# Attention with deeper loads, and token rows turned by a DMA transpose instead of TensorE

## The chip, the cores and the metric

The kernel runs on one core of one Trainium2 chip. The metric is device time in microseconds (us): the median of several executions of the whole program. The engines are TensorE (PE; PEld is its weight load, which overlaps the matmuls), VectorE (DVE), ScalarE (ACT), GpSimd (POOL) and SyncE (SP), which here only issues DMAs. Each engine runs its instructions in program order and waits on semaphores.

## What is computed

Three stages follow each other on 3072 tokens of width 512.

```python
# 1: chunked attention, B=4, H=8, S=768, head width 64; 24 chunks of 32 queries
for c in range(nc):                      # keys: 8 memory, 16 left, 32 own, 8 right
    scores = scale * q_c @ k_full.T
    a = softmax(scores)
    out[:, :, c_start:c_end] = a @ v_full
# 2: mixture of experts, 8 experts, the best two for each token
noisy_logits = x @ w_gate + log1p(exp(x @ w_noise)) * noise
h = relu(x[mask] @ w1[e]);  out[mask] += weight * (h @ w2[e])     # 512 -> 1024 -> 512
# 3: maxout
h = maximum(maximum(x @ w1, x @ w2), x @ w3);  return h @ w_out    # 512 -> 768 -> 512
```

All of it is float32. The large products of stages 2 and 3 split each operand into a high part (float32r) and a low part (the rest), and take three matmuls for each product (`mm3`).

## The kernel before

**Attention** goes over 24 tiles `u` of 128 tokens, six to a batch. For each tile SP loads `qs` (queries), `kS` (172 key columns a head pair, `KW`) and `vS`, each into one of two buffers. GpSimd spreads `qs` into `qD` (`spread`), waiting on one semaphore for queries and keys together; TensorE makes scores (`score`), turns the probabilities (`probs_t`), turns the tile of attention before (`xa_t`), takes the gate logits of the one before that (`gate`), and multiplies by v (`pvs`). VectorE takes the maximum, subtracts, copies half of the turned probabilities and normalizes (`norm`, which writes `xa`). ScalarE takes the exponential (`exps`), and copies the other half (`low`) and the turned tile (`xta_copy`). SP stores `xa` to `x_dram`. On SP's queue the order in an iteration is the load of q and k for tile u+2 (after `scores` of tile u), the load of v for u+1 (after `pv` of u-1) and the store of tile u-1 (after `normed`).

**Routing** ranks the tokens by expert and makes a table `tokidx` of the token in each row of up to 55 tiles of 128 rows (53 of them real with these inputs). `r_done` says that the table is there; a list of small VectorE steps after it (L842 to L853, until `r_tiles`) makes the schedule of the weights.

**Experts** go over the tiles `t`. GpSimd gathers 128 token rows by indirect DMA into `xg`, one of two buffers. TensorE turns them in four transposes into PSUM (`xg_t`, tile t+2 in the iteration of t), ScalarE rounds them to `xTH`, and VectorE makes the rest, `xTL`. In the iteration of t TensorE runs `h_t(t)` (8 transposes), `xg_t(t+2)`, `up(t+1)` (24 matmuls) and `down(t)` (24). ScalarE makes `hTH`, `xTH`, the due weights, `hs` by relu, and `ys`; VectorE makes `hTL(t)` and then `xTL(t+2)`.

**Weights** come in 76 chunks of 512 KB through the two buffers `raw`. SP loads chunk n as soon as the chunk two before is split (`w_split`). ScalarE makes the high part `wH` (`high_first` for the first 8 chunks, `high_due` in the expert loop), and GpSimd the low part `wL` (`low_part` at L390, `low_due`). The ring holds two experts of 8 chunks; 32 pairs of chunks come due in the expert loop, at most one pair a tile for most tiles. `up(1)` is the first to need all 8 chunks of expert 0; `up(0)` needs four.

Of the kernel before, what the change touches and what calls it, by code (L numbers as in the profile page):

```python
# [10 lines left out]
I32 = mybir.dt.int32  # L11
ACT = mybir.ActivationFunctionType
# [4 lines left out]
P = 128  # L17
# [6 lines left out]
D = H * DH  # L24
# [3 lines left out]
KW = (CPT - 1) * STEP + KEYS  # L28
# [28 lines left out]
def build(nc, qT, kW, vW, wgn, noise, weights, out):  # L57
    x_dram = nc.dram_tensor("x_rows", (N, D), F32, kind="Internal").ap()
    y_dram = nc.dram_tensor("y_rows", (ROWS, D), F32, kind="Internal").ap()

    with ExitStack() as ctx:
# [9 lines left out]


# [35 lines left out]
        rden = sb("rden", [P, H], F32, sc)  # L108
        iota_rm = sb("iota_rm", [P, SPREADS * RS, TOPK * U], F16, sc)
# [20 lines left out]
        cmpT = [sb(f"cmpT{i}", [P, T, NE], F32, sc) for i in range(3)]  # L130
        et = sb("et", [P, T], F32, sc)
        et_i = sb("et_i", [P, T], I32, sc)
        m_s = sb("m_s", [P, 8, U], F32, sc)
        small = sb("small", [P, 8, NE], F32, sc)
        small_i = sb("small_i", [P, 2, NE], I32, sc)
        pairs_i = sb("pairs_i", [P, 2, 2], I32, sc)
# [3 lines left out]
        xg = [sb(f"xg{i}", [P, D], F32, sc) for i in range(2)]  # L140
# [8 lines left out]
        g_more = [sb(f"g_more{i}", [P, D], F32, sc) for i in range(4)]  # L149
        sc.close()  # L150
# [38 lines left out]
        XG_ps = ps("XG_ps", [P, DK, P], sc)  # L189
# [15 lines left out]
        ld_kq = [sem(f"ld_kq{i}") for i in range(2)]  # L205
        ld_v = [sem(f"ld_v{i}") for i in range(2)]
# [31 lines left out]
        w_landed = [sem(f"w_landed{i}") for i in range(2)]  # L238
        w_high = sem("w_high")
# [5 lines left out]
        xg_T = sem("xg_T")  # L245
# [32 lines left out]
        @block.sync  # L278
        def _(sp):
            def load_kq(u, j, first=False):  # L280
                if not first:
                    sp.wait_ge(scores, u - 1)
                sp.dma_start(qs[j][:], qT[bass.ds(u, 1)].rearrange("o p a b c -> (o p) a b c")).then_inc(ld_kq[j], 16)
                sp.dma_start(kS[j][:], kW[bass.ds(u, 1)].rearrange("o p a b -> (o p) a b")).then_inc(ld_kq[j], 16)

            def load_v(u, j, first=False):
                if not first:
                    sp.wait_ge(pv, u - 1)
                sp.dma_start(vS[j][:], vW[bass.ds(u, 1)].rearrange("o p a b c d -> (o p) a b c d")).then_inc(ld_v[j], 16)
# [5 lines left out]
            load_kq(0, 0, True)  # L295
            load_kq(1, 1, True)
            load_v(0, 0, True)
            load_v(1, 1, True)
            sp.dma_start(wg[:], wgn).then_inc(ld_const, 16)
            sp.dma_start(noise_s, noise).then_inc(ld_const, 16)  # L300
            load_kq(2, 0)
            with sp.Fori(0, U // 2 - 2) as i:
                for j in range(2):
                    u = 2 * i + 1 + j
                    load_kq(u + 2, (1 + j) % 2)
                    load_v(u + 1, j)
                    store_x(u - 1, j)
            load_kq(U - 1, 1)
            load_v(U - 2, 0)
            store_x(U - 4, 0)  # L310
            load_v(U - 1, 1)

            def load_w(n, r, j, first=False):
                if not first:
                    sp.wait_ge(w_split, n - 1)
                sp.dma_start(raw[j][:], weights[bass.ds(n, 1)].rearrange("o p c -> (o p) c")).then_inc(w_landed[j], 16)

            load_w(0, 0, 0, True)
            load_w(1, 0, 1, True)
            for u in range(U - 3, U):  # L320
                store_x(u, u % 2)
            with sp.Fori(0, NCH // 2 - 1) as i:
                for j in range(2):
                    load_w(2 * i + 2 + j, i + 1, j)
# [15 lines left out]
        def _(pool):  # L340
# [12 lines left out]
            def spread(u, r, j, first=False):  # L353

                pool.wait_ge(ld_kq[j], 32 * (r + 1))
                if not first:
                    pool.wait_ge(scores, u - 1)
                apart()
                for h in range(2):
                    pool.tensor_scalar(qD[j][64 * h:64 * h + 64, :, :, h, :], qs[j][64 * h:64 * h + 64], 1.0, 0.0,  # L360
# [4 lines left out]
            spread(0, 0, 0, True)  # L365
            spread(1, 0, 1, True)
# [10 lines left out]
            with pool.Fori(0, SPREADS) as i:  # L377
                for j in range(2):
                    spread(2 * i + 2 + j, i + 1, j)
                    wide, rows = ((iota_tm, TS), (iota_rm, RS))[j]  # L380
                    pool.tensor_copy(wide[:, bass.ds(i * rows, rows), :],
                                     numbers[:, bass.ds(i * rows, rows)].unsqueeze(2).to_broadcast([P, rows, TOPK * U])
# [3 lines left out]
            def low_part(n, j, at):  # L386
# [4 lines left out]
                                   ALU.subtract).then_inc(w_split, 1)  # L391

# [9 lines left out]
            def gather(t, r, j, first=False):  # L402
                if not first:
                    pool.wait_ge(xg_landed[j], 16 * r)
                    pool.wait_ge(xg_T, t - 1)
# [8 lines left out]
            def low_due(t):  # L414

                start = pool.value_load(pieces_i[0:1, bass.ds(t, 1)], min_val=EP, max_val=POOL_CH // PC)
                end = pool.value_load(pieces_i[0:1, bass.ds(t + 1, 1)], min_val=EP, max_val=POOL_CH // PC)
                with pool.If(start < end):
                    with pool.Fori(start, end) as piece:
                        for j in range(PC):  # L420
                            low_part(PC * piece + j, j, (PC * piece) % (RING // CH) * CH + j * CH)
# [17 lines left out]
            for j in range(2):  # L439
                pool.wait_ge(xg_landed[j], 16 * ((T + 1 - j) // 2))  # L440
            pool.wait_ge(xg_T, T)
# [31 lines left out]
        def _(act):  # L473
# [16 lines left out]
            def high_first(n):  # L490
                act.wait_ge(w_landed[n % 2], 16 * (n // 2 + 1))
# [8 lines left out]
            xta_copy(0, 0, True)  # L500
            exps(2, 0)
            low(2, 0)
            xta_copy(1, 1, True)
            exps(3, 1)
# [9 lines left out]
            xta_copy(U - 2, 0)  # L514
            xta_copy(U - 1, 1)

# [34 lines left out]
            def xTH_copy(t, j, first=False):  # L551
                act.wait_ge(xg_T, t + 1)
                if not first:
                    act.wait_ge(l1_done, t - 1)
                act.copy(xTH[j][:], XG_ps[:]).then_inc(xTH_ready, 1)
# [6 lines left out]
            def high_due(t):  # L562

                start = act.value_load(pieces_i[0:1, bass.ds(t, 1)], min_val=EP, max_val=POOL_CH // PC)
                end = act.value_load(pieces_i[0:1, bass.ds(t + 1, 1)], min_val=EP, max_val=POOL_CH // PC)
                with act.If(start < end):
                    with act.Fori(start, end) as piece:

                        free = act.value_load(free_i[0:1].rearrange("p e q -> p (e q)")[:, bass.ds(piece - EP, 1)],
                                              min_val=1, max_val=T + 1)  # L570
                        act.wait_ge(tiles_done, free)
                        for j in range(PC):
                            act.wait_ge(w_landed[j], 16 * (piece + 1))

                            act.sem_inc(act_waited, 1)
                            act.copy(wH[:, bass.ds((PC * piece) % (RING // CH) * CH + j * CH, CH)],  # L576
# [22 lines left out]
            act.dma_start(y_dram[SURE * P:ROWS, :], x_dram[0:ROWS - SURE * P, :]).then_inc(y_filled, 16)  # L599
# [80 lines left out]
        def _(dve):  # L680
# [22 lines left out]
            def norm(u, r, j, first=False):  # L703
# [6 lines left out]
                if not first:  # L710
                    dve.wait_ge(x_stored[j], 16 * r)
# [137 lines left out]
            step(ts(pieces_i[:, 0:1], iota_t[:, 0:1], float(EP), None, ALU.add))  # L849
            step(ts(pieces_i[:, 1:], et[:], float(EP), None, ALU.add))  # L850
# [5 lines left out]

            def xT_low(t, j):
                dve.wait_ge(xTH_ready, t + 1)
                dve.tensor_tensor(xTL[j][:], XG_ps[:], xTH[j][:].bitcast(F32), ALU.subtract).then_inc(xTL_ready, 1)
# [4 lines left out]

            xT_low(0, 0)
            xT_low(1, 1)
            for j in range(2):
# [57 lines left out]
            def split_rest(n0, n1):  # L925

                for n in range(n0, n1):
                    at = slice(n * CH % RING, n * CH % RING + CH)
                    dve.wait_ge(w_landed[n % 2], 16 * (n // 2 + 1))
# [26 lines left out]
        def _(pe):  # L956
# [7 lines left out]
            def score(u, r, j, first=False):  # L964
                pe.wait_ge(ld_kq[j], 32 * (r + 1))
                pe.wait_ge(q_spread, 2 * u + 2)
                if not first:
                    pe.wait_ge(shifted, u - 1)
                for hp in range(HP):
                    for k in range(CPT):  # L970
                        c, g = divmod(k, 2)
                        last = mm(S_ps[j][64 * c:64 * c + 64, 2 * hp + g, :], qD[j][:, hp, k],
                                  kS[j][:, hp, k * STEP:k * STEP + KEYS],
# [334 lines left out]
```

## Time and profile before

| | |
|---|---|
| device time, median of 3 runs | 1249.18 us (1248.2 to 1250.06) |
| profiled execution: its own time, its span | 1250.7 us, 1249.0 us |
| granted TensorE clock, mean | 0.989 of full |
| busy: PE, PEld | 1209.7 us (97%), 1018.2 us (82%) |
| busy: DVE, ACT, POOL | 339.9 us, 355.1 us, 326.3 us (26 to 28%) |
| attention, until the last gate logits | to about 120 us |
| routing, until the first expert matmul | 120 to 158 us |
| experts, until the last product | 158 to 817 us |
| last stage | 817 to 1249 us |

The span runs from the first to the last instruction. A busy PE in this table is one with a matmul somewhere in its pipeline. Times of a stretch are from the start of the span.

### The profile page before, as it was taken

How to read it: one execution, taken by the hardware profiler on the slowest of the kernel's cores; microseconds unless marked ns; L12 is line 12 of the kernel's file. 1: busy time of each engine (PE TensorE's matmuls, PEld its weight loads, DVE VectorE, ACT ScalarE, POOL GpSimd, SP SyncE). 2: the span in 40 equal slices, each digit the busy share in tenths (PEclk: the TensorE clock that was granted, in tenths of full speed). 3: DMA queues.
4: the chain of work that ended last, by engine and by line, in shares of the span. 5: the costliest groups of instructions: out<-in, count | busy, mean ns of one | idle time of the engine just before them, and what ended most of it. 6: DMA issues, size and time to landing. Idle time of an engine off the chain costs nothing.

```text
span 1249.0 us, 22781 instructions
## 1 busy us (share of the span) xinstructions
PE 1209.7 (97%) x7291; PEld 1018.2 (82%) x7292; DVE 339.9 (27%) x519; ACT 355.1 (28%) x487; POOL 326.3 (26%) x329
## 2 busy tenths in 40 slices
PE   7997899999999999999999999979999999999998
PEld 7986878888888888888888888778888888888887
DVE  5777821111111111111111111134441314232120
ACT  2434143243332332433323333312111111111111
POOL 4332254034251340431423405233030201110000
PEclk9999799999999999999999999999999999999999
DMA  8997236133232241331523314332120111110001
GB/s 272 313 317 254 70 119 208 42 109 109 76 120 74 85 133 34 109 117 34 146 81 109 109 43 118 93 110 61 43 67 35 51 51 34 60 36 18 24 1 68
DMA packets 44468, 123.35 MB, mean 99 GB/s; under 512 B 5808, under 2 KB 5936, under 8 KB 44400
## 3 DMA queue, kind: packets, MB, share of 16 engines
q1 hardware_dynamic: 28512, 80.10, 19.8%
q0 software_dynamic: 8240, 27.01, 8.0%
q10 hardware_dynamic: 7680, 15.73, 3.3%
q8 instruction: 27, 0.44, 0.2%
q14 instruction: 9, 0.07, 0.0%
HBM read 96.34 MB, written 28.31 MB: 100 GB/s over the span
## 4 chain that ended last, share of the span: by engine, by line
PE 90%; DVE 3%; DMA 3%; issue 1%; POOL 1%; SPq 1%; ACT 1%; POOLq 0%; ACTq 0%; DVEq 0%
PE A_ps L1067 8%; PE A_ps L1068 8%; PE A_ps L1069 8%; PE Y_ps L1067 8%; PE H_ps L1067 8%; PE Y_ps L1069 8%; PE H_ps L1069 8%; PE Y_ps L1068 8%; PE H_ps L1068 8%; PE HT_ps L1101 4%; DMA kS<-kW 3%; PE XG_ps L1076 2%; PE C_ps L1069 1%; PE X_ps L1069 1%; PE C_ps L1068 1%; PE X_ps L1068 1%
## 5 line engine op out<-in xcount | busy, mean ns | idle before, releaser
L390 POOL TENSOR_TENSOR wL<-raw,wH 128x1024 f32 (+1 forms) x68 | 162.2, 2406 | 242.6 <-ACT wH L576 239.3
L863 DVE TENSOR_TENSOR hTL<-HT_ps,hTH 128x1024 fp32r<-128x1024 f32 x55 | 67.4, 1225 | 562.6 <-ACT hTH L560 562.6
L1067 PE MATMUL A_ps<-x2TH,wH 128*128 128x512 f32 (+1 forms) x456 | 176.4, 387 | 1.4 <-DVE x2TL L897 1.4
L1069 PE MATMUL A_ps<-x2TH,wL 128*128 128x512 f32 (+1 forms) x456 | 174.4, 382 | 0.0
L1068 PE MATMUL A_ps<-x2TL,wH 128*128 128x512 f32 (+1 forms) x456 | 174.4, 382 | 0.0
L1067 PE MATMUL H_ps<-wH,xTH 128*128 (+1 forms) x424 | 171.5, 404 | 0.4 <-issue 0.4
L1067 PE MATMUL Y_ps<-wH,hTH 128*128 (+1 forms) x424 | 167.8, 396 | 2.6 <-DVE hTL L863 2.6
L1069 PE MATMUL Y_ps<-wH,hTL 128*128 (+1 forms) x424 | 166.8, 393 | 0.0
L1069 PE MATMUL H_ps<-wH,xTL 128*128 (+1 forms) x424 | 166.2, 392 | 0.0
L1068 PE MATMUL Y_ps<-wL,hTH 128*128 (+1 forms) x424 | 165.1, 389 | 0.0
L1068 PE MATMUL H_ps<-wL,xTH 128*128 (+1 forms) x424 | 164.8, 389 | 0.0
L1067 PEld LDWEIGHTS A_ps<-x2TH,wH 128*128 128x128 f32 x456 | 85.6, 188 | 19.5 <-DVE x2TL L897 1.6
L1069 PEld LDWEIGHTS A_ps<-x2TH,wL 128*128 128x128 f32 x456 | 85.6, 188 | 18.7
L1068 PEld LDWEIGHTS A_ps<-x2TL,wH 128*128 128x128 f32 x456 | 85.6, 188 | 17.7
L538 ACT COPY ys<-Y_ps 128x512 f32<-128x512 f32 x53 | 31.1, 587 | 241.5 <-PE Y_ps L1069 241.5
L1067 PEld LDWEIGHTS Y_ps<-wH,hTH 128*128 128x128 f32 x424 | 80.1, 189 | 18.8 <-issue 2.8
L1069 PEld LDWEIGHTS Y_ps<-wH,hTL 128*128 128x128 f32 x424 | 79.9, 188 | 18.7
L1069 PEld LDWEIGHTS H_ps<-wH,xTL 128*128 128x128 f32 x424 | 79.6, 188 | 18.5
L1068 PEld LDWEIGHTS Y_ps<-wL,hTH 128*128 128x128 f32 x424 | 80.0, 189 | 17.8
L1068 PEld LDWEIGHTS H_ps<-wL,xTH 128*128 128x128 f32 x424 | 79.8, 188 | 15.6
L1067 PEld LDWEIGHTS H_ps<-wH,xTH 128*128 128x128 f32 x424 | 79.8, 188 | 14.8 <-issue 0.6
L532 ACT ACTIVATE hs<-H_ps 128x1024 f32<-128x1024 f32 x54 | 55.5, 1028 | 100.7 <-PE H_ps L1069 99.8
(183 smaller groups left out, 1457.9 us busy)
## 6 DMA issues: line engine op xcount, KB each, us to landing
raw<-weights SPq DMA_DIRECT2D x76, 512.0 KB, 3.5
y_rows<-ys ACTq DMA_DIRECT2D x53, 256.0 KB, 2.7
vS<-vW SPq DMA_DIRECT2D x24, 520.0 KB, 5.1
kS<-kW SPq DMA_DIRECT2D x24, 344.0 KB, 4.7
qs<-qT SPq DMA_DIRECT2D x24, 256.0 KB, 3.7
x_rows<-xa SPq DMA_DIRECT2D x24, 256.0 KB, 4.5
out<-raw SPq DMA_DIRECT2D x24, 256.0 KB, 2.0
y_rows<-x_rows ACTq DMA_DIRECT2D x1, 1792.0 KB, 8.3
```

The costliest lines, as they stand in the source:

```text
L390: pool.tensor_tensor(wL[:, bass.ds(at, CH)], raw[j][:], wH[:, bass.ds(at, CH)].bitcast(F32), ALU.subtract).then_inc(w_split, 1)
L532: act.activation(hs[:], H_ps[:], ACT.Relu).then_inc(h_ready, 1)
L538: act.copy(ys[j][:], Y_ps[j][:]).then_inc(y_ready, 1)
L863: dve.tensor_tensor(hTL[:], HT_ps[:], hTH[:].bitcast(F32), ALU.subtract).then_inc(hTL_ready, 1)
L1067: mm(out_, xH, wH_, start=first, stop=False)
L1068: mm(out_, xH, wL_, start=False, stop=False)
L1069: return mm(out_, xL, wH_, start=False, stop=last)
L1076: last = tr(XG_ps[:, k, :], xg[j][:, k * P:(k + 1) * P], ident[:])
L1101: last = tr(HT_ps[:, k, :], hs[:, k * P:(k + 1) * P], ident[:])
```

## The change

Four things change.

- **Loads of attention.** q and v get four buffers (`NB`) and are loaded three tiles ahead. k is loaded once for each batch (892 columns, `KL`) into one of two buffers, the first batch in three pieces and the others in two halves. q has a semaphore of its own. The loops over tiles on SP, PE and GpSimd are written out.
- **Planes.** ScalarE copies `xa` into `xp`, the 16-bit low halves of all 512 numbers and then the high halves (`planes`), and `x_dram` holds these.
- **Turning of gathered rows.** SP issues a DMA transpose of the gathered 1024 16-bit columns from `xg` to `xTp`, VectorE joins the planes into `xc` (`x_join`), and `xTH` and `xTL` are made from `xc` instead of PSUM. TensorE's `xg_t` goes away.
- **Loads of weights.** SP loads the first 6 chunks and the last 2. GpSimd issues the other 68, each just after its `low_part` of the chunk two before.

Some small arrays move. The rows that fill unused rows of `y_dram` come from the weights instead of `x_dram`. The core of the diff:

```diff
+KL = (NT * CPT - 1) * STEP + KEYS
+KT = [0] + [(i * CPT - 1) * STEP + KEYS for i in (1, 3, NT)]
+NB = 4
...
+            def load_q(u):
+                if u >= NB:
+                    sp.wait_ge(q_spread, 2 * (u - NB) + 2)
+                sp.dma_start(qs[u % NB][:], qT[u]).then_inc(ld_q[u % NB], 16)
+            def load_v(u):
+                if u >= NB:
+                    sp.wait_ge(pv, u - NB + 1)
+                sp.dma_start(vS[u % NB][:], vW[u]).then_inc(ld_v[u % NB], 16)
...
             def store_x(u, j):
-                sp.wait_ge(normed, u + 1)
-                sp.dma_start(x_dram[bass.ds(u * P, P), :], xa[j][:]).then_inc(x_stored[j], 16)
+                sp.wait_ge(x_planes, u + 1)
+                sp.dma_start(x_dram[bass.ds(u * P, P), :], xp[j][:].rearrange("p two c -> p (two c)")).then_inc(x_stored[j], 16)
...
+            load_q(0)
+            load_k_first(0)
+            load_q(1)
+            load_v(0)
+            load_k_first(1)
+            load_v(1)
             sp.dma_start(wg[:], wgn).then_inc(ld_const, 16)
+            load_q(2)
+            load_v(2)
+            load_k_first(2)
             sp.dma_start(noise_s, noise).then_inc(ld_const, 16)
+            for u in range(U):
+                if u + 3 < U:
+                    load_q(u + 3)
+                    load_v(u + 3)
+                if u % NT in (1, 2) and u // NT + 1 < B:
+                    load_k(u // NT + 1, u % NT - 1)
+                if 1 <= u < U - 2:
+                    store_x(u - 1, (u - 1) % 2)
...
+            def transpose_x(t, r, j, first=False):
+                sp.wait_ge(xg_landed[j], 16 * (r + 1))
+                sp.sem_inc(sp_waited, 1)
+                if not first:
+                    sp.wait_ge(x_joined, t - 1)
+                sp.sem_inc(sp_waited, 1)
+                sp.dma_start_transpose(out=xTp[j][:], in_=xg[j][:]).then_inc(xT_landed[j], 16)
...
             def low_part(n, j, at):
                 pool.tensor_tensor(wL[:, bass.ds(at, CH)], raw[j][:], wH[:, bass.ds(at, CH)].bitcast(F32),
                                    ALU.subtract).then_inc(w_split, 1)
+                pool.wait_ge(w_split, n + 1)
+                apart()
+                pool.dma_start(raw[j][:], weights[bass.ds(n + 2, 1)].rearrange("o p c -> (o p) c")
+                               ).then_inc(w_landed[j], 16)
...
             def gather(t, r, j, first=False):
                 if not first:
                     pool.wait_ge(xg_landed[j], 16 * r)
-                    pool.wait_ge(xg_T, t - 1)
+                    pool.wait_ge(xT_landed[j], 16 * r)
...
+            def planes(u, r, j, first=False):
+                act.wait_ge(normed, u + 1)
+                if not first:
+                    act.wait_ge(x_stored[j], 16 * r)
+                act.copy(xp[j][:],
+                         xa[j][:].bitcast(U16).rearrange("p (c two) -> p two c", two=2)).then_inc(x_planes, 1)
...
                     xta_copy(u - 1, j)
+                    planes(u - 1, i + 1, j)
                     exps(u + 1, j)
...
             def norm(u, r, j, first=False):
-                    dve.wait_ge(x_stored[j], 16 * r)
+                    dve.wait_ge(x_planes, u - 1)
...
+            def x_join(t, r, j):
+                dve.wait_ge(xT_landed[j], 16 * (r + 1))
+                dve.wait_ge(xTL_ready, t)
+                dve.tensor_copy(xc[:].bitcast(U16).rearrange("p k (c two) -> p two k c", two=2),
+                                xTp[j][:].rearrange("p (two k) c -> p two k c", two=2)).then_inc(x_joined, 1)
...
+            x_join(0, 0, 0)
             xT_low(0, 0)
+            x_join(1, 0, 1)
             xT_low(1, 1)
+            x_join(2, 1, 0)
...
                     hT_low(t)
                     xT_low(t + 2, j)
+                    x_join(t + 3, i + 1 + j, 1 - j)
...
-            xg_t(0, 0, 0, True)
-            keep_warm(HT_ps[:, 1, :], 10)
+            keep_warm(HT_ps[:, 1, :], 60)
...
                     h_t(t)
-                    xg_t(t + 2, i + 2, j)
                     up(t + 1, (1 + j) % 2)
                     down(t, j)
```

## Rows read from the trace of the kernel before

**Rows 1.** DMA share of the span in 40 slices, on the page.
```profile
DMA  8997236133232241331523314332120111110001
```

**Rows 2.** The chain that ended last, shares by engine, on the page.
```profile
PE 90%; DVE 3%; DMA 3%; issue 1%; POOL 1%; SPq 1%; ACT 1%; POOLq 0%; ACTq 0%; DVEq 0%
```

**Rows 3.** Windows: PE, PEld, DVE, ACT, POOL busy, clock, DMA share, GB/s.
```profile
22.90:109.60 86.70, 79.85 (x1524) 75.62 (x1522) 60.03 (x115) 32.22 (x57) 33.51 (x57) 0.98 0.92 310
300.00:400.00 100.00, 100.00 (x491) 83.52 (x490) 14.58 (x16) 33.11 (x41) 29.18 (x25) 1.00 0.30 92
```

**Rows 4.** DMA issues of the page: count, KB each, us to landing.
```profile
raw<-weights SPq DMA_DIRECT2D x76, 512.0 KB, 3.5
...
vS<-vW SPq DMA_DIRECT2D x24, 520.0 KB, 5.1
kS<-kW SPq DMA_DIRECT2D x24, 344.0 KB, 4.7
...
x_rows<-xa SPq DMA_DIRECT2D x24, 256.0 KB, 4.5
out<-raw SPq DMA_DIRECT2D x24, 256.0 KB, 2.0
...
xg<-x_rows,ix POOLq DMA_INDIRECT x53, 4.4
```

**Rows 5.** Timeline of attention: start, length, engine, line, tile, idle before.
```profile
22.94 0.66 PE L983 MATMUL T_ps<-ident,pr 128*128 128x128 f32 x4
...
60.77 0.66 PE L983 MATMUL T_ps<-ident,pr 128*128 128x128 f32 x4
...
63.64 0.63 ACT L476 ACTIVATE pr<-pr 128x512 f32<-128x512 f32 x1 [1.04 <-DVE pr L694]
...
64.84 0.66 PE L983 MATMUL T_ps<-ident,pr 128*128 128x128 f32 x4
...
68.39 1.06 PEld L972 LDWEIGHTS S_ps<-kS,qD 128*64 128x64 f32 x32 [0.67 <-POOL qD L360]
```

**Rows 6.** The chain that ended last in attention: start, length, what.
```profile
70.45 5.01 DMA kS<-kW
...
109.58 0.60 PE T_ps L983 x4
```

**Rows 7.** The same chain in the expert stage.
```profile
781.20 0.87 PE HT_ps L1101 x8
782.08 0.44 PE XG_ps L1076 x4
...
793.52 0.87 PE HT_ps L1101 x8
```

**Rows 8.** Groups by line: busy us, mean ns, idle before and its releaser.
```profile
L390 POOL TENSOR_TENSOR wL<-raw,wH 128x1024 f32 (+1 forms) x68 | 162.2, 2406 | 242.6 <-ACT wH L576 239.3 <-ACT wH L492 3.3
...
L863 DVE TENSOR_TENSOR hTL<-HT_ps,hTH 128x1024 fp32r<-128x1024 f32 x55 | 67.4, 1225 | 562.6 <-ACT hTH L560 562.6
L576 ACT CAST wH<-raw 128x1024 f32 x64 | 64.0, 1047 | 39.2 <-issue 39.2
...
L555 ACT CAST xTH<-XG_ps 128x512 fp32r<-128x512 f32 x55 | 32.6, 592 | 20.9 <-PE XG_ps L1076 20.9
```

**Rows 9.** Timeline from the end of routing into the expert stage.
```profile
147.29 1.19 POOL L398 DMA_INDIRECT xg<-x_rows,tokidx  x1 [38.04 <-DVE tokidx L836]
...
149.47 5.22 DVE L846 TENSOR_SCALAR cmpT<-cmpT 128x440 f32<-128x440 f32 x1
...
156.87 0.68 DVE L859 TENSOR_TENSOR xTL<-XG_ps,xTH 128x512 fp32r<-128x512 f32 x1
...
158.05 0.19 PEld L1067 LDWEIGHTS H_ps<-wH,xTH 128*128 128x128 f32 x1
...
160.46 4.78 POOL L390 TENSOR_TENSOR wL<-raw,wH 128x1024 fp32r<-128x1024 f32 x2 [3.27 <-ACT wH L492]
...
166.88 0.19 PEld L1067 LDWEIGHTS H_ps<-wH,xTH 128*128 128x128 f32 x1 [0.59 <-issue]
```

More of the change, by code:

```diff
@@ L11 @@
 I32 = mybir.dt.int32
+U16 = mybir.dt.uint16
 ACT = mybir.ActivationFunctionType
@@ L69, in ps @@
             return scope.enter_context(nc.psum_tensor(name, shape, F32))
+        sc = ExitStack()
+        sb("under_high_slot_0", [P, W], F32, sc)
+        kB = [sb(f"kB{i}", [P, HP, KL], F32, sc) for i in range(2)]
+        sb("under_low_slot_0", [P, 2 * W - 2 * HP * KL], F32, sc)
+        vS = [sb(f"vS{i}", [P, HP, 2, 2, VC], F32, sc) for i in range(NB)]
+        qs = [sb(f"qs{i}", [P, HP, CPT, CHUNK], F32, sc) for i in range(NB)]
+        xp = [sb(f"xp{i}", [P, 2, D], U16, sc) for i in range(2)]
+        sc.close()
+        sc = ExitStack()
+        sb("under_slots", [P, RING + W], F32, sc)
+        cmpT = [sb(f"cmpT{i}", [P, T, NE], F32, sc) for i in range(3)]
+        et = sb("et", [P, T], F32, sc)
+        et_i = sb("et_i", [P, T], I32, sc)
+        sc.close()
         wH = sb("wH", [P, RING], F32R)
@@ L149, in build @@
         g_more = [sb(f"g_more{i}", [P, D], F32, sc) for i in range(4)]
+        xTp = [sb(f"xTp{i}", [P, 2 * DK, P], U16, sc) for i in range(2)]
+        xc = sb("xc", [P, DK, P], F32, sc)
         sc.close()
@@ L238, in build @@
         w_landed = [sem(f"w_landed{i}") for i in range(2)]
+        w_first = [sem(f"w_first{i}") for i in range(2)]
+        w_last = [sem(f"w_last{i}") for i in range(2)]
         w_high = sem("w_high")
@@ L244, in build @@
         xg_landed = [sem(f"xg_landed{i}") for i in range(2)]
-        xg_T = sem("xg_T")
+        x_planes = sem("x_planes")
+        xT_landed = [sem(f"xT_landed{i}") for i in range(2)]
+        x_joined = sem("x_joined")
+        sp_waited = sem("sp_waited")
         xTH_ready = sem("xTH_ready")
@@ L279, in _ @@
         def _(sp):
[L280 to L289, printed above, removed]
@@ L315, in load_w, with load_first @@
+            def load_first(n):
+                if n >= 2:
                     sp.wait_ge(w_split, n - 1)
-                sp.dma_start(raw[j][:], weights[bass.ds(n, 1)].rearrange("o p c -> (o p) c")).then_inc(w_landed[j], 16)
-            load_w(0, 0, 0, True)
-            load_w(1, 0, 1, True)
+                sp.dma_start(raw[n % 2][:], weights[n]).then_inc(w_first[n % 2], 16)
+            load_first(0)
+            load_first(1)
             for u in range(U - 3, U):
                 store_x(u, u % 2)
-            with sp.Fori(0, NCH // 2 - 1) as i:
-                for j in range(2):
-                    load_w(2 * i + 2 + j, i + 1, j)
+            for n in range(2, EC // 2 + 2):
+                load_first(n)
@@ L326, in store_o @@
+            transpose_x(T - 1, (T - 1) // 2, 0)
+            for n in range(POOL_CH + 2, NCH):
+                sp.wait_ge(w_split, n - 1)
+                sp.dma_start(raw[n % 2][:], weights[n]).then_inc(w_last[n % 2], 16)
             def store_o(u, j):
@@ L351, in _, with spread @@
             pool.wait_ge(const_step, 4)
-            def spread(u, r, j, first=False):
-                pool.wait_ge(ld_kq[j], 32 * (r + 1))
-                if not first:
+            def spread(u):
+                j = u % 2
+                pool.wait_ge(ld_q[u % NB], 16 * (u // NB + 1))
+                if u >= 2:
                     pool.wait_ge(scores, u - 1)
@@ L500, in _ @@
             xta_copy(0, 0, True)
+            planes(0, 0, 0, True)
             exps(2, 0)
@@ L503, in _ @@
             xta_copy(1, 1, True)
+            planes(1, 0, 1, True)
             exps(3, 1)
@@ L551, in xTH_copy @@
             def xTH_copy(t, j, first=False):
-                act.wait_ge(xg_T, t + 1)
+                act.wait_ge(x_joined, t + 1)
                 if not first:
                     act.wait_ge(l1_done, t - 1)
-                act.copy(xTH[j][:], XG_ps[:]).then_inc(xTH_ready, 1)
+                act.copy(xTH[j][:], xc[:]).then_inc(xTH_ready, 1)
             def hTH_copy(t):
@@ L1069, in mm3 @@
                 return mm(out_, xL, wH_, start=False, stop=last)
-            def xg_t(t, r, j, first=False):
-                pe.wait_ge(xg_landed[j], 16 * (r + 1))
-                if not first:
-                    pe.wait_ge(xTL_ready, t)
-                for k in range(DK):
-                    last = tr(XG_ps[:, k, :], xg[j][:, k * P:(k + 1) * P], ident[:])
-                last.then_inc(xg_T, 1)
             def up(t, j, first=False):
```

181 lines of the change are left out of this document (84 added, 97 removed).

## The prediction, made before the change was timed

> **What bounds the kernel now.** I read the slices and the chain's shares first, then windows, and then the timeline of one tile in each stage. TensorE carries 90% of the chain that ended last [rows 2]. The DMA engines are near full only in the first four slices, which is attention, and mostly at 1 to 4 tenths later [rows 1]. So the two stages have different limits.
>
> In the expert stage TensorE never stops: in 100 us it is busy for 100.00, with VectorE at 15 and GpSimd at 29 [rows 3]. A tile takes 793.52 - 781.20 = 12.32 us, and 0.44 of it is the turning of the gathered rows, exclusive of what overlaps it [rows 7]. Whatever leaves TensorE here is worth its full time; other engines cost nothing until they are late.
>
> In attention a tile takes (109.58 - 22.94) / 19 = 4.56 us [rows 5, 6], with the DMAs 92% busy at 310 GB/s [rows 3]. Where nothing is late, two neighbouring turns of probabilities lie 64.84 - 60.77 = 4.07 us apart; the next scores wait 0.67 us for GpSimd's `qD` [rows 5], and that waits for k, 5.01 us in flight [rows 6]. So attention is set by loads that are issued late, with TensorE's own 4.07 us close below.
>
> **The turning of rows.** It takes four transposes from each expert tile. Of 55, one comes ahead of `up(0)`, and the one or two next to the start and the last ones lie beside waits for weights or for ScalarE; I count 51 on the path: 51 x 0.44 = 22.4 us gained [rows 7]. What replaces them is off TensorE. A join moves 1024 16-bit columns; the nearest row is VectorE's 1.23 us for 128x1024, on an engine that waits 562.6 us for `hTH` in that stage [rows 8]. `xTH` and `xTL` keep their lengths, 0.59 [rows 8] and 0.68 us [rows 9]. A join is queued ahead of `hT_low` of the next tile, so a late transpose would block that; the cover is about 10 us of idle VectorE a tile. If a join must wait for GpSimd's pair of `low_part` (4.78 us [rows 9]), it still ends before the next `hTH`.
>
> The unknown is the time L from issue to landing of the DMA transpose of 256 KB. The shortest landing of a 256 KB DMA is 2.0 us, the gather's 4.4, the loads' under pressure 5.1 [rows 4]. Eight blocks of 128 columns one after the other, each at the shortest landing, would be 16. I take 5, as a plain transfer of that size is nearest.
>
> The rows give TensorE 0.44 us for four float32 blocks [rows 7]. The Trainium skill (VectorE: DVE Perf Modes, "The three transpose paths") gives 1309 ns for one 128x128 16-bit block by the DMA crossbar and advises TensorE where PSUM will do as destination; eight blocks in series would be 10.5 us by its figure. Whether the blocks add up, no row here shows. The rival below named "slow but hidden" is the case that such a rule leads to.
>
> What L may be: the queue in the loop is gather(t+3), behind `low_due(t-1)`; with a due pair that ends about 11 us after the head of its iteration (`hTH` 1 us, `wH` 2 x 1.05, `wL` 2 x 2.41 [rows 8], two GpSimd DMA issues of about 1.2 each, as the indirect one [rows 9]). So the gather lands some 4.5 us into the next iteration (4.4 [rows 4]), and its join must not hold up `hT_low` two iterations on: L up to about 10 is hidden. In throughput SP issues one transpose a tile, and waits for the gather into a buffer that the transpose before last must free: above the new tile time of 12.32 - 0.44 = 11.88 us it becomes the bound.
>
> **The start of the experts.** Gathers are issued at 147.29 [rows 9] and 1.5 us later. Before, `xTL(0)` was made at 156.87, when VectorE's list was through [rows 9]. With L = 5: gather 3.5 (an estimate below the 4.4 of [rows 4], as the queue is empty), transpose landed at 155.8, hidden behind that list; then join 1.23, `xTH` 0.59, `xTL` 0.68 and some 0.2 of hand-overs: `up(0)` at 159.6 instead of 158.05 [rows 9]. `up(1)` waits for chunk 7: the join of tile 1 at about 160.8, its `xTH`, then `wH` of chunks 6 and 7 to 163.4, `wL` of 6, a DMA issue of 1.2, `wL` of 7 to about 168.4, against 166.88 before [rows 9]. Loads 6 and 7 are issued by GpSimd after `wL` of 4 and 5, as early as SP did it but for 1 us. So +1.5 us. The other way: VectorE's 5.22 us step of 440 columns lasts exactly while GpSimd's pair of `low_part` runs [rows 9]; the DMA issue now splits that pair, and VectorE may be let in 2.3 us earlier: down to -1. With L = 10 the transposes of tiles 0 and 1 come in series at 160.8 and 170.8, and `up(1)` starts near 178.5: +12.
>
> **Weights.** In the loop a chunk's load is needed a tile later and lands in 3.5 us [rows 4]; GpSimd gets 64 issues of about 1.2 us in 650 us, where it is 29% busy [rows 3]: 0. If GpSimd were late, TensorE would wait for `w_split`, but an expert's eight chunks come due in its first four tiles of 6 or 7, so two tiles are spare.
>
> **Attention.** k by batch is 4 x 1.83 MB instead of 24 x 0.352, so a tile moves 1.36 MB instead of 1.41. The rate seen, 310 GB/s at 92% [rows 3], is 337 at full, and a tile's bytes take 1.36 / 0.337 = 4.04 us. TensorE wants 4.07. Both floors are the same, so no better than 0.49 a tile is to be had: 19 tiles x 0.49 = 9.3 us, and about 1 us at the start, where q no longer waits for k. What may take it back: the three-tile lead makes a long queue, and a store of x lies behind it; `planes` needs the store two before, and `exps` of the next tile is behind `planes` on ScalarE. `planes` itself is one copy of 1024 columns, 1.05 us by the nearest row [rows 8], in a gap of 1.04 us before `exps` [rows 5]: just hidden when nothing is late. The k halves of the next batch also put 0.9 MB extra, 2.7 us, into each of two tiles in six. I take 7 us of the 10, with bounds 0 (full DMAs, no gain) and 10. At the end `planes(22)` fits in the wait for the last turned tile, and x is stored some 2 us later, 15 us ahead of its first reader: 0. The last stage: 0, as the last two loads wait for the same split.
>
> **Sum.** 1250.7 - 22.4 - 7 + 1.5 = 1222.8 us for the profiled execution, which is 1.5 above the median shown; so 1221.3 for the median. I say 1221.
>
> **The rivals.**
>
> *Slow but hidden*: L between 7 and 12. The spare time of the loop hides it, but the start pays L - 5 about twice over: +12 at L = 10. 1221 + 10.5 = 1232. For it: the serial blocks. Against: 16 engines are 70% idle there [rows 3]. 0.14.
>
> *Attention gives nothing*: the DMAs are as full with four buffers as with two, or `planes` and its store take the place of the k wait. 1221 + 7 = 1228, up to 1231. For it: 92% busy. Against: 4.07 us tiles occur with the old loads. 0.13.
>
> *TensorE's sequencer shows*: `up` reads two registers before its first matmul; behind the first, unfilled turns a gap of 0.59 us in weight loads stands before H [rows 9], and in full flow the four transposes help to hide it. Without them up to 0.35 of a tile's 0.44 comes back: 51 x 0.35 = 18, so 1239; half of it likelier. Against: eight transposes still stand ahead. 0.08.
>
> *Transposes bound the experts, slower*: one mechanism, L above the tile. Each us above 11.88 costs 52 us, and the start pays 14. It decides at -29.4 + 14 + 52 (L - 11.88) = 0, L = 12.2. At L = 14, 1249.2 - 29.4 + 16 + 110 = 1346. The 16 us bound lies in it, and so would a transpose that writes two bytes at a time. Against: nothing but the plain transfers' 2 to 5 us. 0.15.
>
> *The change does next to nothing*: L near 12, 0.02.
>
> **Numbers.** The forecast itself, 1211 to 1226, has 0.48. A measurement here can tell 0.2%, 2.5 us. Faster is all but the last two: 0.83; same 0.02, slower 0.15. The range takes in the forecast, both middle rivals and most of the sequencer's: 1210 to 1241, leaving out some 0.18, nearly all above.
>
> **What would show it.** Right: `XG_ps` gone and expert tiles of 11.88 us; attention tiles near 4.2 us, with the wait of `qD` for k gone; SP's transposes landing in about 5 us; `up(1)` near the old distance from `r_done`; VectorE's wait for `xTp` nowhere ahead of a late `hTL`. Wrong: TensorE idle before `Y_ps` on `hTL`, or before `H_ps` on `xTL`, once a tile, means slow transposes; a gap before `H_ps` with "issue" means the sequencer; ScalarE waiting for `x_rows` in attention means the stores.

## The result, and the profile after

The changed kernel takes 1236.43 us (median of 4 runs, 1236.0 to 1239.21), against 1249.41 for the kernel before on the same chip (4 runs): ratio 0.9897, 95% interval 0.9881 to 0.9913. It gains 13 us; 28 were forecast. The profiled execution took 1236.56 us with a span of 1234.7 (before 1249.0), so 14.3 us of span have to be found. Here is where they lie, by first starts in both traces:

| stretch | before | after | gained | forecast |
|---|---|---|---|---|
| start to the last gate logits | 118.98 | 112.20 | 6.8 | 7 |
| to the table (`tokidx`) | 27.8 | 27.8 | 0 | 0 |
| table to the first `h_t` | 18.2 | 21.1 | -2.9 | -1.5 |
| 52 expert tiles, first `h_t` to the 53rd | 640.6 | 628.5 | 12.2 | 22.4 |
| from there to the end | 443.4 | 445.2 | -1.9 | 0 |

So attention came out near the forecast, and the expert loop gave half.

**Attention.** The windows' columns are those of [rows 3].

```profile
23.00:103.00 80.00, 75.95 (x1531) 73.50 (x1528) 60.10 (x115) 50.13 (x76) 33.52 (x57) 1.00 0.84 303
300.00:400.00 100.00, 100.00 (x464) 81.54 (x464) 24.84 (x25) 34.09 (x41) 35.14 (x33) 1.00 0.45 115
```

The DMA share fell from 0.92 to 0.84, and TensorE's busy share rose. Nineteen tiles, from the turn of probabilities at 23.16 to that at 102.60, take 4.18 us each; [rows 5, 6] gave 4.56. The timeline of one tile and the next turns:

```profile
61.46 0.66 PE L1071 MATMUL T_ps<-ident,pr 128*128 128x128 f32 x4
...
63.11 1.05 ACT L556 COPY xp<-xa 128x1024 uint16<-128x1024 uint16 x1
...
64.42 0.63 ACT L530 ACTIVATE pr<-pr 128x512 f32<-128x512 f32 x1 [0.26 <-DVE pr L764]
...
65.35 0.66 PE L1071 MATMUL T_ps<-ident,pr 128*128 128x128 f32 x4
...
66.16 0.43 SPq L321 DMA_DIRECT2D kB<-kW  x1
```

`planes` is 1.05 us and ends 0.26 us before `exps` may start: hidden. A tile in which nothing is late takes 65.35 - 61.46 = 3.89 us, less than the 4.07 that the forecast called a floor. Tiles beside the loads of k halves (one is issued at 66.16) take up to 5.8 (77.38 to 83.14), with `qD` waiting for `qs`. The two nearly cancel.

**The loop.** Landings of the DMA issues, in the columns of [rows 4]:

```profile
raw<-weights POOLq DMA_DIRECT2D x68, 512.0 KB, 4.2
...
x_rows<-xp SPq DMA_DIRECT2D x24, 256.0 KB, 3.6
...
xTp<-xg SPq DMA_TRANSPOSE x55, 3.1
...
xg<-x_rows,ix POOLq DMA_INDIRECT x53, 3.9
```

Groups by line, in the columns of [rows 8], and then one row of the chain of waits (total us, times, longest):

```profile
L442 POOL TENSOR_TENSOR wL<-raw,wH 128x1024 f32 (+1 forms) x68 | 163.8, 2408 | 229.2 <-ACT wH L645 225.5
...
L939 DVE TENSOR_TENSOR hTL<-HT_ps,hTH 128x1024 fp32r<-128x1024 f32 x55 | 67.3, 1224 | 290.9 <-ACT hTH L629 290.9
L930 DVE COPY xc<-xTp 128x1024 uint16<-128x1024 uint16 x55 | 68.4, 1243 | 197.2 <-DMA xTp<-xg 195.2
```

```profile
DVE xc L930 <- DMA xTp<-xg: 195.2, 35, 9.8
```

`XG_ps` is gone. A transpose lands in 3.1 us (forecast 5). The join's mean of 1243 ns hides two kinds: the median is 0.76 us and the longest 3.37. VectorE waits for transposes 195 us in all, and that costs nothing: TensorE stays busy for 100.00 of 100 us. So the mechanism works, and yet a tile takes 12.07 us and not 11.88. This is seen in the matmuls that the change didn't touch. Before, the first and last of the 24 matmuls of `down` in one tile, and the next `h_t`:

```profile
301.09 1.04 PE L1101 MATMUL HT_ps<-ident,hs 128*128 128x128 f32 x8
...
307.89 0.39 PE L1067 MATMUL Y_ps<-wH,hTH 128*128 x1
...
313.15 0.39 PE L1069 MATMUL Y_ps<-wH,hTL 128*128 x1
```

After, two neighbouring `h_t` and the `down` between them:

```profile
306.81 1.03 PE L1172 MATMUL HT_ps<-ident,hs 128*128 128x128 f32 x8
...
313.28 0.40 PE L1146 MATMUL Y_ps<-wH,hTH 128*128 x1
...
318.65 0.40 PE L1148 MATMUL Y_ps<-wH,hTL 128*128 x1
318.88 1.03 PE L1172 MATMUL HT_ps<-ident,hs 128*128 128x128 f32 x8
```

(313.15 - 307.89) / 23 = 0.2287 us from matmul to matmul before, (318.65 - 313.28) / 23 = 0.2335 after. The clock is 1.00 in both. 48 such steps a tile by about 4.4 ns are 0.21 us, and by 52 tiles 11 us: half of what the turning gave.

**The start of the experts**, in the order of [rows 9]:

```profile
139.66 14.49 PE L1045 MATMUL HT_ps<-ident 128*128 128x128 f32 x110
139.96 0.21 DVE L906 TENSOR_SCALAR tokidx<-G_ps 128x55 int32<-128x55 f32 x1 [2.95 <-PE G_ps L1139]
...
140.47 1.20 POOL L454 DMA_INDIRECT xg<-x_rows,tokidx  x1 [40.54 <-DVE tokidx L906]
...
142.65 2.91 DVE L916 TENSOR_SCALAR cmpT<-cmpT 128x440 f32<-128x440 f32 x1
...
147.02 2.02 DVE L920 CAST pieces_i<-et 128x55 int32<-128x55 f32 x1
...
149.50 0.75 DVE L930 COPY xc<-xTp 128x1024 uint16<-128x1024 uint16 x1
...
150.28 0.62 ACT L624 CAST xTH<-xc 128x512 fp32r<-128x512 f32 x1 [20.29 <-DVE xc L930]
...
150.93 0.69 DVE L935 TENSOR_TENSOR xTL<-xc,xTH 128x512 fp32r<-128x512 f32 x1 [0.69 <-ACT xTH L624]
...
154.01 0.48 PE L1146 MATMUL H_ps<-wH,xTH 128*128 128x512 f32 x1
```

In the kernel before, VectorE's step of 5.22 us [rows 9] stands beside this pair of `low_part`:

```profile
149.75 4.68 POOL L390 TENSOR_TENSOR wL<-raw,wH 128x1024 fp32r<-128x1024 f32 x2
```

A DMA issue now splits the pair, and the step takes 2.91 us. But a later step of 55 columns takes 2.02 us beside the second half of the pair, where 0.21 us was enough before. So from the table to the end of VectorE's list it is 9.5 us instead of 10.1, about half a microsecond less. `xTL(0)` is ready at 151.62. But `up(0)` starts only at 154.01, right after the row of 110 warming transposes, which lasts until 154.15. The change had raised `keep_warm` from 10 to 60 here, and the forecast let that pass.

**The tail.** After the 53rd `h_t` TensorE waits for `hTL` in both kernels, 3.03 us in the changed one and 2.60 us in the one before. Then the granted clock is 0.50 for a while, which is 1.2 GHz. Here are that iteration and a stretch of its `down`, in the kernel after and then in the one before:

```profile
789.48:802.11 12.63, 9.60 (x35) 7.58 (x33) 1.82 (x2) 3.14 (x4) 0.00 (x0) 0.73 0.06 21
796.40:799.70 3.30, 3.30 (x9) 2.65 (x8) 0.00 (x0) 0.00 (x0) 0.00 (x0) 0.50 0.00 0
```

```profile
805.65:816.89 11.24, 8.64 (x38) 6.96 (x37) 1.82 (x2) 3.12 (x4) 0.00 (x0) 0.85 0.07 25
813.00:816.40 3.40, 3.40 (x16) 2.80 (x15) 0.00 (x0) 0.00 (x0) 0.00 (x0) 1.00 0.02 5
```

The clock was at 0.50 for 6.8 us after and for 3.4 us before. The iteration takes 12.63 us instead of 11.24, and this is nearly all of the tail's difference: from the 53rd `h_t` to the first matmul of `A_ps` it is 28.6 us against 27.1. The runs below do not tie it to the change. The same way takes 27.4 us in the changed kernel with equal operand places (3.4 us at 0.50), and 25.5 us in the kernel before shifted by 64 bytes, where the clock stayed at 1.00 behind this wait.

### The profile page after: what moved, and what is told of

Read it like the earlier page. It is cut to its first block and busy times, and to the rows that moved or that the text cites. A ratio compares the mean times of both kernels' runs of the same rounds, so it can differ in the third digit from the quotient of the medians.

```text
span 1234.7 us, 22396 instructions
## 1 busy us (share of the span) xinstructions
PE 1201.0 (97%) x7121; PEld 1000.6 (81%) x7122; DVE 407.4 (33%) x574; ACT 379.1 (31%) x511; POOL 376.3 (30%) x397
## 5 line engine op out<-in xcount | busy, mean ns | idle before, releaser
L1147 PE MATMUL Y_ps<-wL,hTH 128*128 (+1 forms) x424 | 168.8, 398 | 0.0
L1147 PE MATMUL H_ps<-wL,xTH 128*128 (+1 forms) x424 | 167.4, 395 | 0.0
L930 DVE COPY xc<-xTp 128x1024 uint16<-128x1024 uint16 x55 | 68.4, 1243 | 197.2 <-DMA xTp<-xg 195.2
L1148 PEld LDWEIGHTS Y_ps<-wH,hTL 128*128 128x128 f32 x424 | 80.4, 190 | 19.5
L1148 PEld LDWEIGHTS H_ps<-wH,xTL 128*128 128x128 f32 x424 | 79.6, 188 | 19.5
L1146 PEld LDWEIGHTS H_ps<-wH,xTH 128*128 128x128 f32 x424 | 79.7, 188 | 17.5 <-issue 0.9
L985 DVE TENSOR_TENSOR hm<-hm,A_ps 128x512 f32<-128x512 f32 x36 | 24.8, 688 | 207.8 <-ACT hm L709 207.8
```

Of the source, the lines that this page charges most:

```text
L930: dve.tensor_copy(xc[:].bitcast(U16).rearrange("p k (c two) -> p two k c", two=2), xTp[j][:].rearrange("p (two k) c -> p two k c", two=2)) ...
L985: dve.tensor_tensor(hm[f % 2][:], hm[f % 2][:], a[:, 1], ALU.max).then_inc(max_ab, 1)
L1146: mm(out_, xH, wH_, start=first, stop=False)
L1147: mm(out_, xH, wL_, start=False, stop=False)
L1148: return mm(out_, xL, wH_, start=False, stop=last)
```

## The experiments

All ratios are to the kernel before, run on the same chip beside each version, with the 95% interval. The small arrays moved by the change (1120 bytes a partition) lie ahead of the experts' and the last stage's tiles in SBUF, so every tile of the two stages has another start. The first theory was that this start alone sets the distance of matmuls; the rival, that the loads or the DMA transposes do.

**Moving the starts of the changed kernel by 32 bytes.**

```diff
+        sb("pad", [P, 8])
-        iy = [sb(f"iy{i}", [P, TOPK], I32, sc) for i in range(2)]
+        iy_both = sb("iy", [P, 2, TOPK], I32, sc)
+        iy = [iy_both[:, i] for i in range(2)]
```

> The changed kernel with 32 bytes of padding a partition, so that xTH, xTL, hTH, hTL and the h2 tiles of group 0 start at a multiple of 64 bytes again, as in the kernel before (in the changed kernel they start 32 bytes past one). Theory A (start of the stationary operand): matmuls of the experts come 229 ns apart again instead of 233.3, a tile takes 11.85 us instead of 12.07, and the time falls by 52 x 0.22 = 11 to 12 us to about 1225 (ratio to before about 0.980). Theory B (the DMA transposes, the join or GpSimd's loads slow TensorE's reads of SBUF): the tile stays at 12.07 us and the time at 1236.

1233.0 us (1230.49 to 1233.78, 4 runs), ratio 0.9859 [0.984, 0.9877]. The distance stayed 233 ns in the experts and fell to 229 in `A_ps`. Nothing else was changed that the two stages touch, so starts matter, but a start at a multiple of 64 bytes is not the rule.

**The same with a shorter warming row.** The edit above, and:

```diff
-            keep_warm(HT_ps[:, 1, :], 60)
+            keep_warm(HT_ps[:, 1, :], 42)
```

> The same with 42 instead of 60 warming transposes ahead of the experts. In the changed kernel xTL(0) is ready at 151.6 us and the row of warming transposes ends at 153.9. If TensorE's own queue is what delays the start, up(0) starts 2.2 us earlier; up(1) waits for chunk 7, whose wH follows the join of tile 1, and keeps its place, so the time gains 0 to 1 us. Rival: all 2.2 us are gained.

1232.16 us (1231.48 to 1233.3, 4 runs), ratio 0.9856 [0.984, 0.9873]. From table to first `h_t` it took 19.5 us instead of 21.5, but the table came 2.4 later in this profiled execution, and the medians can't tell the two kernels apart. Inconclusive; it is tried again below.

**Moving the starts of the kernel before**, whose loads and turning are the old ones: 32, 64, 192 and 1088 bytes, in four kernels (`[P, 8]`, 16, 48 and 272).

```diff
+        sb("pad", [P, 8])
```

> The kernel before with 32 bytes of padding ahead of all tiles of the stages. Theory A: experts' matmuls 233.3 ns apart, the tile 12.31 + 0.22 = 12.53 us, the time up by 11 to 12 us to 1261 (ratio 1.009). Theory B: no change.

1261.28 us (1260.38 to 1261.91, 6 runs), ratio 1.0089 [1.0076, 1.0102]: an empty array makes the kernel 12 us slower. The tile takes 12.51 us, the matmuls lie 233.5 ns apart. This needs no new loads and no DMA transpose, and the rival falls.

> The kernel before with 1088 bytes of padding at the same place, which moves the tiles by nearly as much as the change does (1120 bytes) but keeps their starts at multiples of 64. Theory A: no change, 1249. Rival (it is the distance from the weights or the bank that counts): up by about 11 us, as with the change.

1237.62 us (1236.35 to 1239.69, 4 runs), ratio 0.9897 [0.9881, 0.9914]. No theory had this: an empty array gives as much as the whole change. The tile takes 12.25 us, and the last stage, from its first `A_ps` to the last matmul, 405 us instead of 412. One `down`:

```profile
306.66 0.39 PE L1068 MATMUL Y_ps<-wH,hTH 128*128 x1
...
311.87 0.40 PE L1070 MATMUL Y_ps<-wH,hTL 128*128 x1
```

(311.87 - 306.66) / 23 = 0.2265 us. The stationary tiles (`xTH`, `hTH`) now start 128 bytes into a block of 256, and so does the ring of weights, the moving operand. Three tests of that:

> The kernel before with 192 bytes of padding: the tiles start at multiples of 128 bytes, but in the other half of 256 than the weight ring does. If 128 bytes are what counts: 1237.5 and 227 ns, as b_shift1088. If the same place within 256 bytes as the weights is needed: 229 to 233 ns and about 1249 or above.

1260.42 us (1259.79 to 1262.81, 4 runs), ratio 1.0091 [1.0074, 1.0107]. `xTH` at 0 within 256, the ring at 128:

```profile
307.84 0.40 PE L1068 MATMUL Y_ps<-wH,hTH 128*128 x1
...
313.21 0.40 PE L1070 MATMUL Y_ps<-wH,hTL 128*128 x1
```

0.2335 us again.

> The kernel before with 64 bytes of padding: tiles start at 128 within 256 bytes, as the weight ring does (16512 = 64 x 256 + 128). The runs so far, by the place within 256 bytes of the experts' tiles: 64 gave 229 ns, 96 gave 233.5, 0 gave 233.1, 128 gave 227, 160 and 192 gave 233. So 227 ns, a ratio of 0.990 and 1237.6, as b_shift1088; if the distance of 1088 or a larger unit than 256 bytes is what counts, something else.

1239.57 us (1237.26 to 1240.56, 6 runs), ratio 0.991 [0.9892, 0.9928]. Both at 128, 227 ns; so not the size of the shift, but the place within 256 bytes.

**The ring moved as well.** `b_shift192` with 128 more bytes ahead of the ring, so that the ring is at 0 and `xTH` at 128:

```diff
+        sb("pad_ring", [P, 32])
...
+        sb("pad", [P, 48])
```

> As b_shift192, with 128 bytes more ahead of everything: the ring now starts at a multiple of 256 bytes and the experts' tiles at 128 past one. If it is the place of the tiles alone that counts (128 within 256): fast, 227 ns and 1238. If it is the place of the two operands to each other (equal within 256): slow, 233 ns and 1260, as b_shift192.

1260.98 us (1260.58 to 1262.43, 4 runs), ratio 1.0085 [1.0061, 1.0108]. `xTH` at 128 is now slow, so the tiles' own place does not decide it alone. All kernels fit a rule of the place of the two operands to each other:

| kernel | `xTH` mod 256 | ring mod 256 | `H_ps`, `Y_ps`, ns | tile, us |
|---|---|---|---|---|
| shift 64, shift 1088 | 128 | 128 | 227 to 229 | 12.25 |
| before | 64 | 128 | 229 | 12.31 |
| shift 32 | 96 | 128 | 233.5 | 12.51 |
| shift 192 | 0 | 128 | 233 | 12.51 |
| ring 128, shift 192 | 128 | 0 | 233 | 12.51 |
| after | 160 | 128 | 233 to 233.5 | 12.07 |
| after, 32 bytes on | 192 | 128 | 233 | 12.08 |

In `A_ps` the ring is stationary and `x2TH` moves; there a stationary start 64 above the moving one gave 233 (before), and one 64 below 229 (the changed kernel, 32 bytes on). That is the same order as in the experts: equal 227, stationary 64 below 229, 64 above or anything else tried 233. A tile at 192 gives 233 as the stationary operand of the experts and 229 as the moving one of `A_ps`, which speaks for the rule. It is not fully shown: in every fast kernel both operands are at 128, and no run has them equal at another place.

**The changed kernel with equal places.** `pairs_i` (16 bytes) moves behind `xc` in the experts' scope, so that the tiles start 32 bytes earlier.

```diff
-        pairs_i = sb("pairs_i", [P, 2, 2], I32)
...
+        pairs_i = sb("pairs_i", [P, 2, 2], I32, sc)
```

> The changed kernel with a 16-byte array moved, so that xTH and all tiles of the experts and the last stage start at multiples of 128 bytes, at the very addresses that they have in b_shift1088. Theory A2 (where a tile starts within 128 or 256 bytes sets the distance of the matmuls): 227 ns instead of 233.3 in the experts and in A_ps, a tile 11.77 us instead of 12.07 (16 us over all), the last stage 1368 x 6 ns = 8 us and some 1 to 2 of the products after it: about 1210, ratio to before 0.969, and 27 us less than b_shift1088, the like-for-like pair. Theory B2 (the change itself slows TensorE, by DMA transposes or joins): the like-for-like pair differs by only the 13 us first measured, 1224.

1212.78 us (1211.39 to 1215.51, 5 runs), ratio 0.9706 [0.9691, 0.9722]. Tiles take 11.77 and 11.81 us by turns. Against the kernel before at equal places (1237.62) the change gives 24.8 us, where the sum of the prediction has 27.9. These two were not run beside each other; by their ratios to the kernel before the difference is 0.0191, which is 23.9 us.

**The loads alone**, at equal places: that kernel with `planes`, DMA transposes and joins taken out, and `xg_t` on TensorE and the short warming row put back.

```diff
-                act.copy(xTH[j][:], xc[:]).then_inc(xTH_ready, 1)
+                act.copy(xTH[j][:], XG_ps[:]).then_inc(xTH_ready, 1)
...
+            def xg_t(t, r, j, first=False):
...
-            keep_warm(HT_ps[:, 1, :], 60)
+            keep_warm(HT_ps[:, 1, :], 10)
```

> As a_start128, with the turning of the rows put back on TensorE: no planes, no DMA transpose, no join; the new loads of attention and GpSimd's loads of the weights stay. By the prediction's terms the loads alone give 7 us (7 to 9, since the planes are gone too) against b_shift1088 and the turning 22.4 - 1.5 = 21: 1230, and 20 us above a_start128. Rival (the experts' gain is partly given back elsewhere): less than 15 us above a_start128.

1232.98 us (1231.2 to 1234.74, 4 runs), ratio 0.987 [0.9854, 0.9886]. The loads give 1237.62 - 1232.98 = 4.6 us by the medians (6.0 at the last gate logits of the profiled executions). By the ratios it is 3.4, and as each ratio is known to 0.0017 only, some 2 us, the loads' share is not known to better than 3 us. The turning gives 1232.98 - 1212.78 = 20.2, from two versions run side by side. In the loop of the profiled executions the turning gives 23.4 (637.4 to 614.1 us for 52 tiles, 0.45 each), and 4.3 go back at the start: `up(0)` at 151.1 against 155.4, of which the table explains 1.2. Another 1.7 go back in the tail (25.7 to 27.4 us), where only the second of the two has the clock at 0.50.

**How long may a transpose take?** Each is done twice, one after the other, so that a pair lands 7.4 us after its first issue in the median (6.2 to 11.0).

```diff
+                sp.dma_start_transpose(out=xTp[j][:], in_=xg[j][:]).then_inc(x_twice, 16)
+                sp.wait_ge(x_twice, 16 * t + 16)
```

> As a_start128, with each DMA transpose issued, waited for and issued again into the same place, so that a transpose takes 6 to 7 us instead of 3.1. If the loop hides it, as the prediction said for anything up to 10 us: 3 us at the start and nothing more, 1213. If the join blocks hTL in the tiles with a pair of chunks due: up to 32 x 1 to 3 us more, 1240 to 1300.

1241.23 us (1239.8 to 1242.78, 4 runs), ratio 0.993 [0.9913, 0.9946]: 28.4 us slower than the kernel with single transposes. The timeline of one tile:

```profile
303.95 1.23 SPq L366 DMA_TRANSPOSE xTp<-xg  x1
...
307.08 1.23 SPq L369 DMA_TRANSPOSE xTp<-xg  x1
...
312.47 0.75 DVE L934 COPY xc<-xTp 128x1024 uint16<-128x1024 uint16 x1 [11.37 <-DMA xTp<-xg]
...
313.12 1.21 DVE L943 TENSOR_TENSOR hTL<-HT_ps,hTH 128x1024 fp32r<-128x1024 f32 x1
...
314.47 0.49 PE L1150 MATMUL Y_ps<-wH,hTH 128*128 x1 [1.21 <-DVE hTL L943]
```

The join at 312.47, 8.5 us after the first issue, waits for the second landing, `hTL` stands behind it, and TensorE stands 1.21 us for `hTL`. The waits in sum:

```profile
DVE xc L934 <- DMA xTp<-xg: 354.9, 47, 15.1
...
PEld Y_ps L1150 <- issue: 23.5, 15, 4.5
...
PE Y_ps L1150 <- DVE hTL L943: 17.5, 13, 4.0
```

So the forecast's "L up to about 10 is hidden" does not hold: pairs of 7.4 us cost 28. With single transposes of 3.1 nothing showed. The cost is not even over the tiles. Of the 27.5 us more in the loop, 16.4 lie in three iterations, the first, the fourth and the 52nd (17.87, 18.61 and 16.35 us against 12.79, 11.81 and 11.81), and a part of it is the clock, which fell around the longest waits:

```profile
166.95:173.70 6.75, 5.02 (x12) 3.98 (x13) 3.94 (x5) 1.17 (x2) 4.81 (x5) 0.50 0.59 184
214.75:221.50 6.75, 5.33 (x13) 4.17 (x14) 2.31 (x4) 3.53 (x4) 2.39 (x1) 0.50 0.48 79
```

The waits of the matmuls grew by 18.6 us in the loop; the rest, 9 us, is about what 17 us at half the clock cost.

**Is it the join's place in VectorE's queue?** The same, with the join for tile t+2 moved from the end of one iteration into the next, behind its `hT_low` and just ahead of the `xT_low` that needs it.

```diff
-            x_join(2, 1, 0)
...
+                    x_join(t + 2, i + 1, j)
...
-                    x_join(t + 3, i + 1 + j, 1 - j)
```

> As a_start128_twice, with each join moved one tile later on VectorE's queue, to just behind hT_low and just ahead of the xT_low that needs it. The doubled transposes (8 to 9 us with their waits) cost 28 us more than single ones, and TensorE waited 41 us for hTL. If the join blocks hTL only by its place in VectorE's queue: nearly all of it comes back, 1215. If the transposes (or the queue of gather and transpose) are too slow in throughput: it stays near 1241.

1252.17 us (1244.58 to 1258.0, 10 runs), ratio 1.0011 [0.999, 1.0031]. The 41 us of the expectation add 23.5 and 17.5, the same waits seen by weight loads and by matmuls; 17.5 is the wait. VectorE's wait for transposes fell from 354.9 to 62.6 us, but TensorE's waits moved from `Y_ps` to `H_ps`, which needs `xTL`, and to `HT_ps`; the time did not fall but rose by some 10 us. The traced execution, 1244.71 us, is one of the two quickest of the ten. The place of the join alone is not the limit. What in the loop of gather, transpose, join and `low_part` sets it stays open.

**The best version**: equal places, and 42 in place of 60 in the warming.

> As a_start128, with 42 instead of 60 warming transposes. In a_pad32_warm42 the way from the table to the first transposes of the hidden layer was 19.5 us instead of 21.5, but routing came out later by 2.4 us, and the time was the same. If that lateness was chance: 1211, 1 to 2 us less than a_start128. If warming sets the clock so that it evens out: 1213.

1209.85 us (1208.86 to 1212.3, 5 runs), ratio 0.9675 [0.9655, 0.9695]. The start of the experts:

```profile
139.56 11.43 PE L1045 MATMUL HT_ps<-ident 128*128 128x128 f32 x92
139.87 0.22 DVE L906 TENSOR_SCALAR tokidx<-G_ps 128x55 int32<-128x55 f32 x1 [2.95 <-PE G_ps L1139]
...
150.86 0.69 DVE L935 TENSOR_TENSOR xTL<-xc,xTH 128x512 fp32r<-128x512 f32 x1 [0.69 <-ACT xTH L624]
...
151.70 0.48 PE L1146 MATMUL H_ps<-wH,xTH 128*128 128x512 f32 x1 [0.60 <-DVE xTL L935]
```

`up(0)` now starts 11.8 us behind the table, right after `xTL(0)`; it was 13.8 with 60. Of the 2.9 us between the medians 2.0 are this. `up(1)` comes 2.0 us sooner too (20.5 us behind the table instead of 22.5), so it did not keep its place for chunk 7, as the expectation of the first try had it.

## Why the prediction was right and wrong

The direction was right and 1236 lies in the range of 1210 to 1241, but far from the forecast of 1221 and in none of the cases for the reason that they gave. By its own steps:

- **The failing step** is "the new tile is 12.32 - 0.44 = 11.88 us", and under it that the moved small arrays were costed at nothing, in fact not at all. The 48 other matmuls of a tile were taken to keep their length. They came 4.4 ns further apart each, as the stationary operand, 64 bytes below the moving one within 256 bytes before, came to lie 32 above it. That is 0.21 us a tile, so 12.07 us instead of 11.88, and 11 us in all. With equal places the tile is 11.77 or 11.81 us.
- **The turning, 22.4 us.** Right in mechanism and size: 23.4 in the loop, and 20.2 in all with the start, against 22.4 - 1.5 = 20.9 forecast.
- **The landing, L = 5 us.** It is 3.1, by the page of the changed kernel. The Trainium skill (Advanced Engine Details and Errata, "X-Bar Transpose (TRN2)") says that TRN2's transpose DMAs are as fast as regular ones; the trace agrees, as 3.1 us lies beside 3.6 for `x_rows` and 3.9 for the gather, all 256 KB. The forecast's reading of eight blocks in series, 10.5 us, did not occur.
- **"L up to about 10 is hidden"** was wrong, and it cost nothing only because L is 3.1. At 7.4 us, the doubled run, it cost 28 us. The price of the rival "slow but hidden" (+12 from the start alone) was thus far too low. The working looked at one tile with a pair of chunks due, as if the next began afresh. In the doubled run the delay adds up over neighbouring tiles with pairs due: in three iterations in a row, up to the one shown, the join comes 3.2, 3.7 and 5.7 us after the first `h_t` transpose, and behind the last of them `hTL` is late.
- **The start, +1.5 us.** It was +2.9. The two estimates worked on the chain of data, which ended 1.2 us sooner after the table than forecast (11.7 us instead of 12.8): VectorE's list was through 0.5 us sooner and the join took 0.75 us instead of 1.23. "VectorE may be let in 2.3 us earlier" held for one step, and a later one took most of it back. What came last was TensorE's own warming row, 110 transposes of 0.13 us, of which the text said nothing. With 92 the data is last again.
- **The join**: 0.76 us in the median, not 1.23.
- **Attention, 7 us.** 6.8 in this trace, 4.6 by the medians of the experiment. "No better than 0.49 a tile" did not hold: undisturbed tiles take 3.89 us, and those beside k halves give it back. The 4.07 us were not TensorE's floor; the kernel before already has a tile of 3.91, from 47.33 to 51.24. That the sum fits is partly chance.
- **Weights, 0.** Right: issues on GpSimd took 0.56 us in the median (0.55 to 1.05), not 1.2, and landings of 4.2 us instead of 3.5 held up nothing.
- **The last stage, 0.** In this trace -1.9: 1.4 in the 53rd iteration, where the clock stayed longer at 0.50, and 0.5 not followed further. The matmuls of `A_ps` lie 233 ns apart in both kernels.
- **The rivals.** "Sequencer shows" (1239) would give nearly the measured time for another reason: it wants a gap with "issue" before `H_ps` in each tile; the group's wait is 0.7 us in all. "Attention gives nothing" and "transposes bound the experts" did not occur.

Summed from the parts as measured: 22.4 + 7 - 1.5 from the forecast, less 11 for the matmuls, less 1.4 more at the start, less 1.9 at the end is 13.6, beside 14.3 in the span and 13.0 in the medians. Of the end, 1.4 is a matter of this one execution's clock, as far as the runs tell.

## What to carry to other kernels

Before an edit of a kernel bound by TensorE is costed, list every array that it adds, drops or moves, and where that puts the operands of the matmuls that stay; then read the distance between matmul starts, not only counts and gaps, since 4 ns in each can eat half of a gain. Compare two versions at equal operand places, or an empty array of 32 bytes can make the verdict. And when data comes sooner or later at a stage's start, look for what else runs there on the waiting engine, such as a fixed row of warming work.

## What the runs showed of the hardware

- Matmuls of 128x128 by 128x512 in float32r start 227 ns apart when stationary and moving operand start at the same place within 256 bytes (only 128 past a multiple of 256 was run), 229 with the stationary 64 bytes below, and 233 at the other distances tried (32 above and below, 64 above, 128). An empty array moved the whole kernel between 1237.6 and 1261.3 us, at full clock. Why the place counts was not tried, nor were 96 or 160 bytes.
- A DMA transpose of 128 rows by 1024 16-bit columns from SBUF to SBUF lands in 3.1 us (3.0 to 7.3), as a plain transfer of 256 KB does; SP is held 1.23 us for each issue. Two in a row, the second after the first has landed, took 7.4 us in the median with the waits (6.2 to 11.0).
- A VectorE step on 440 float32 columns took 5.22 us beside GpSimd's pair of `low_part` (4.68 us) and 2.91 when a DMA issue split that pair; its neighbours of the same size take 0.39 to 0.62 us.
- Behind a wait of TensorE of 2.6 to 3.0 us at the end of the experts the granted clock was 0.50 for 6.8 us in the changed kernel, for 3.4 us in the kernel before, and stayed at 1.00 in the kernel before shifted by 64 bytes: 28.6, 27.1 and 25.5 us to the first matmul of `A_ps`. What tells the three apart stays open.
